# The first projection group in whole fp32 instead of in high and low parts, and a later place for the split of its weights

### What is the reference?

```python
def _moe2_ref(x, w_in, w_out) -> np.ndarray:
    h = x @ w_in                       # 2304 x 512 @ 512 x 2048
    relu6 = np.clip(h + 3.0, 0.0, 6.0)
    g = h * relu6 / 6.0
    return (g @ w_out).astype(np.float32)   # 2304 x 2048 @ 2048 x 512
```

### Which lines change?

The first group (p = 0) of the first chunk is no longer split. TensorE multiplies g_sb and the loaded w_out chunks 0 and 1 directly in fp32, four matmuls in place of twelve. g_hi and g_lo are not made for this group, so their counts start one group later. w_out's chunks 0 and 1 are split last, in the iteration of the last group, and TensorE waits for all of w_lo ahead of the loop. ScalarE splits one pair of w_out chunks per group, always after `relu`; `copy_combine(3)` and `copy_combine(4)` come somewhat earlier in ScalarE's order. One filler matmul stands before the first projection instead of three.

```diff
--- before.py
+++ after.py
@@ -174,7 +174,6 @@
         hi_split, lo_split = sem("w_out_hi_split"), sem("w_out_lo_split")
         h_done, relued, gated = sem("h_done"), sem("relued"), sem("gated")
         first_h, first_relued, first_gated = sem("first_h"), sem("first_relued"), sem("first_gated")
-        first_high, first_low = sem("first_high"), sem("first_low")
         ghi_ready, glo_ready = sem("ghi_ready"), sem("glo_ready")
         fp_done, y_done = sem("fpair_done"), sem("y_done")
         y_copied = [sem("y_copied0"), sem("y_copied1")]
@@ -275,6 +274,10 @@
 
         def wout_chunk(c):
             return wout_sb[c // WROWS][:, c % WROWS, :]
+
+
+
+        SPLIT_ORDER = [c % GC for c in range(2, GC + 2)]
 
         def load_half_heads(eng, src, dst, first_landed, landed):
             for i, done in enumerate((first_landed, landed)):
@@ -440,8 +443,8 @@
             pool.tensor_copy(pick[:, :, 2:4, :], ident[:, :].rearrange("p (j s) -> p j s", s=SLOTS)
                              .unsqueeze(2).broadcast_to([P, QUADS, 2, SLOTS])).then_inc(picked, 1)
 
-            for c in range(GC):
-                pool.wait_ge(hi_split, c + 1)
+            for x, c in enumerate(SPLIT_ORDER):
+                pool.wait_ge(hi_split, x + 1)
                 pool.tensor_sub(w_lo[:, c, :], wout_chunk(c), w_hi[:, c, :].bitcast(f32)).then_inc(lo_split, 1)
 
         @block.scalar
@@ -551,10 +554,6 @@
                 act.activation(u_sb[:, 0, 0:CHUNK], hidden_bank(0, 0, 0), ACT.Relu, bias=3.0).then_inc(first_relued, 1)
                 act.wait_ge(h_done, 1)
                 act.activation(u_sb[:, 0, CHUNK:2 * CHUNK], hidden_bank(0, 0, 1), ACT.Relu, bias=3.0).then_inc(relued, 1)
-                act.wait_ge(first_gated, 1)
-                act.activation(g_hi[:, 0, 0:CHUNK], g_sb[:, 0, 0:CHUNK], ACT.Copy).then_inc(first_high, 1)
-                act.wait_ge(gated, 1)
-                act.activation(g_hi[:, 0, CHUNK:2 * CHUNK], g_sb[:, 0, CHUNK:2 * CHUNK], ACT.Copy).then_inc(ghi_ready, 1)
 
             def out_rows(m):
                 act.wait_ge(y_done, m + 1)
@@ -580,22 +579,19 @@
             copy_combine(0)
             copy_combine(1)
             copy_combine(2)
-            split_high(0)
             first_group()
             relu(1, 1)
             copy_wp(1)
+            copy_combine(3)
             split_high(1)
-            copy_combine(3)
             for n in range(1, FPAIRS):
                 if n == 3:
                     copy_wp(3)
                 high(n, n)
-                relu(n + 1, (n + 1) % FPAIRS)
                 if n == 1:
                     copy_combine(4)
-                for p in {1: (2,), 2: (3, 4)}.get(n, (n + 2,)):
-                    if p < FPAIRS:
-                        split_high(p)
+                relu(n + 1, (n + 1) % FPAIRS)
+                split_high((n + 1) % FPAIRS)
             with act.Fori(1, CHUNKS - 1) as m:
                 chunk(m, False)
             chunk(CHUNKS - 1, True)
@@ -844,20 +840,19 @@
                     dve.wait_ge(ready, 1)
                     dve.scalar_tensor_tensor(out=g_sb[:, 0, halves[i]], in0=u_sb[:, 0, halves[i]], scalar=6.0,
                                              in1=hidden_bank(0, 0, i), op0=ALU.min, op1=ALU.mult).then_inc(done, 1)
-                for i, (ready, done) in enumerate(((first_high, first_low), (ghi_ready, glo_ready))):
-                    dve.wait_ge(ready, 1)
-                    dve.tensor_sub(g_lo[:, 0, halves[i]], g_sb[:, 0, halves[i]], g_hi[:, 0, halves[i]].bitcast(f32))\
-                       .then_inc(done, 1)
 
             def gate(n, p):
 
                 dve.wait_ge(relued, n + 1)
-                wait(dve, glo_ready, n - 3)
+
+                if isinstance(n, int) and n == 4:
+                    dve.wait_ge(fp_done, 1)
+                wait(dve, glo_ready, n - 4)
                 dve.scalar_tensor_tensor(out=g_sb[:, p % 4, :], in0=u_sb[:, p % 2, :], scalar=6.0,
                                          in1=bank[p % 4], op0=ALU.min, op1=ALU.mult).then_inc(gated, 1)
 
             def low(n, p):
-                dve.wait_ge(ghi_ready, n + 1)
+                dve.wait_ge(ghi_ready, n)
                 wait(dve, fp_done, n - 1)
                 dve.tensor_sub(g_lo[:, p % 2, :], g_sb[:, p % 4, :], g_hi[:, p % 2, :].bitcast(f32))\
                    .then_inc(glo_ready, 1)
@@ -1203,21 +1198,24 @@
                                      w[:, c, :], start=(p == 0 and i == 0 and a == 0),
                                      stop=(p == FPAIRS - 1 and i == 1 and a == 2))
 
-                if first:
-
+                if first and p == 0:
                     for i in range(2):
-                        if n == 0 and i == 0:
-                            pe.wait_ge(first_low, 1)
-                        else:
-                            pe.wait_ge(glo_ready, n + 1)
+                        pe.wait_ge((first_gated, gated)[i], 1)
+                        pe.wait_ge(wout_in[0], 16)
+                        ins = pe.matmul(bank[4 + kk][:, :], g_sb[:, 0, i * CHUNK + kk * P:i * CHUNK + (kk + 1) * P],
+                                        wout_chunk(i), start=(i == 0), stop=False)
+                elif first:
+
+                    for i in range(2):
+                        pe.wait_ge(glo_ready, n)
                         product(i, g_hi, w_hi, 0)
                         product(i, g_lo, w_hi, 1)
                     for i in range(2):
-                        pe.wait_ge(lo_split, 2 * p + i + 1)
+                        pe.wait_ge(lo_split, 2 * p + i - 1)
                         ins = product(i, g_hi, w_lo, 2)
                 else:
-                    pe.wait_ge(ghi_ready, n + 1)
-                    pe.wait_ge(glo_ready, n + 1)
+                    pe.wait_ge(ghi_ready, n)
+                    pe.wait_ge(glo_ready, n)
                     for i in range(2):
                         for a, (g, w) in enumerate(((g_hi, w_hi), (g_hi, w_lo), (g_lo, w_hi))):
                             ins = product(i, g, w, a)
@@ -1247,7 +1245,7 @@
             hidden(0, 0, 0)
             hidden(1, 0, 1)
             turn_combine(4)
-            occupy(3, bank[4])
+            occupy(1, bank[4])
 
 
             for p in range(FPAIRS):
@@ -1268,6 +1266,7 @@
                     hidden(4, 0, 4)
                     hidden(5, 0, 5)
                 project_rows(p, 0, p, 1)
+            pe.wait_ge(lo_split, GC)
             with pe.Fori(1, CHUNKS - 1) as m:
                 chunk(m, False)
             chunk(CHUNKS - 1, True)
```

### Where does the old version spend its time?

The page is one execution under the profiler, slowest core; times in us unless marked ns, Lnnn a source line. Parts: engine busy times, 40 slices in busy tenths (PEclk is TensorE's granted clock), DMA queues, the critical chain, the costliest instruction groups (busy, mean ns, idle before and its releaser), DMA issues.

```text
span 421.2 us, 9693 instructions
## 1 busy us (share of the span) xinstructions
PE 411.6 (98%) x3448; PEld 334.2 (79%) x3448; DVE 239.4 (57%) x701; ACT 214.3 (51%) x610; POOL 70.3 (17%) x112
## 2 busy tenths in 40 slices
PE   8799999999999999999999999999999999999996
PEld 7688888888888876536778888888888888888885
DVE  5568888778788887113764444354544444353532
ACT  4878878787687721004864343434344343344341
POOL 2233133233213320202890000000000000000000
PEclk9999999999999999999999999999999999999999
DMA  9968989898789879999701000010101001010101
GB/s 178 254 179 250 259 250 233 252 241 232 210 225 263 255 255 367 387 392 402 291 2 50 1 25 25 2 50 0 50 0 50 0 11 39 0 50 0 50 0 50
DMA packets 75587, 61.36 MB, mean 146 GB/s; under 512 B 57888, under 2 KB 57888, under 8 KB 75552
## 3 DMA queue, kind: packets, MB, share of 16 engines
q1 hardware_dynamic: 73456, 60.37, 48.1%
q10 hardware_dynamic: 2096, 0.52, 0.7%
HBM read 56.16 MB, written 4.72 MB: 145 GB/s over the span
## 4 chain that ended last, share of the span: by engine, by line
PE 91%; ACT 5%; issue 2%; DVE 2%; POOL 0%; POOLq 0%; DVEq 0%; ACTq 0%
PE probs_turned L1202 24%; PE out_turned L1202 23%; PE scores L951 7%; PE probs_turned L960 5%; PE out_turned L976 4%; PE scores L1188 4%; PE routes L1004 4%; PE out_turned L980 3%; PE scores L1125 3%; PE scores L1145 3%; ACT probs L482 3%; PE turns L991 2%; PE turns L913 2%; PE routes L930 1%; PE routes L1032 1%
## 5 line engine op out<-in xcount | busy, mean ns | idle before, releaser
L856 DVE SCALAR_TENSOR_TENSOR g<-u,scores 128x512 f32<-128x512 f32 x71 | 48.8, 688 | 101.7 <-ACT u L541 101.7
L546 ACT ACTIVATE g_hi<-g 128x512 fp32r<-128x512 f32 x71 | 44.9, 633 | 114.7 <-PE out_turned L1202 114.3
L482 ACT ACTIVATE probs<-probs,rowmin 128x128 f32<-128x128 f32 (+1 forms) x160 | 61.9, 391 | 1.3 <-DVE rowmin L638 1.3
L1202 PE MATMUL probs_turned<-w_out_hi,g_hi 128*128 128x512 f32 x144 | 57.2, 397 | 0.5 <-DVE g_lo L862 0.4
L1202 PE MATMUL probs_turned<-w_out_hi,g_lo 128*128 128x512 f32 x144 | 56.1, 390 | 0.0
L1202 PE MATMUL out_turned<-w_out_hi,g_lo 128*128 128x512 f32 x144 | 56.1, 389 | 0.0
L1202 PE MATMUL out_turned<-w_out_hi,g_hi 128*128 128x512 f32 x144 | 56.0, 389 | 0.0
L862 DVE TENSOR_TENSOR g_lo<-g,g_hi 128x512 fp32r<-128x512 f32 x71 | 53.6, 755 | 3.8 <-ACT g_hi L546 3.8
L1202 PE MATMUL probs_turned<-w_out_lo,g_hi 128*128 128x512 f32 x144 | 55.5, 395 | 0.0
L1202 PE MATMUL out_turned<-w_out_lo,g_hi 128*128 128x512 f32 x144 | 54.7, 389 | 0.0
L541 ACT ACTIVATE u<-scores 128x512 f32<-128x512 f32 x71 | 41.3, 582 | 0.9 <-PE scores L1188 0.9
(11 more groups left out here) (162 smaller groups left out, 647.2 us busy)
## 6 DMA issues: line engine op xcount, KB each, us to landing
weight_ring<-in_moe_w_dram SPq DMA_DIRECT2D x30, 1024.0 KB, 7.8
out_dram<-y SPq DMA_DIRECT2D x18, 256.0 KB, 2.0
v_in<-in_v_dram SPq DMA_DIRECT2D x16, 256.0 KB, 4.4
weight_ring<-in_moe_w_in_dram SPq DMA_DIRECT2D x8, 512.0 KB, 13.1
weight_ring<-in_moe_w_out_dram SPq DMA_DIRECT2D x8, 512.0 KB, 13.6
q_in<-in_q_dram SPq DMA_DIRECT2D x15, 256.0 KB, 4.5
k_in<-in_k_dram SPq DMA_DIRECT2D x14, 256.0 KB, 4.5
weight_extra<-in_moe_w_dram SPq DMA_DIRECT2D x2, 1024.0 KB, 7.3
```

Of the source, the lines that this page charges most:

```text
L482: act.activation(probs[0:R, m % 2, h, :], probs[0:R, m % 2, h, :], ACT.Exp, bias=rowmin[0:R, m % 2, h:h + 1], scale=-1.0, accum_out=rsum[0 ...
L546: act.activation(g_hi[:, p % 2, :], g_sb[:, p % 4, :], ACT.Copy).then_inc(ghi_ready, 1)
L856: dve.scalar_tensor_tensor(out=g_sb[:, p % 4, :], in0=u_sb[:, p % 2, :], scalar=6.0, in1=bank[p % 4], op0=ALU.min, op1=ALU.mult).then_inc( ...
L1202: return pe.matmul(bank[4 + kk][:, :], g[:, p % 2, i * CHUNK + kk * P:i * CHUNK + (kk + 1) * P], w[:, c, :], start=(p == 0 and i == 0 and ...
```

### How long did it take before?

| | before |
|---|---|
| time, median of 3 runs | 423.29 us (423.26 to 423.38) |
| profiled execution: its time, its span | 423.05 us, 421.2 us |
| TensorE (PE) busy | 411.6 us, 98% of the span |
| VectorE (DVE) busy | 239.4 us, 57% |
| ScalarE (ACT) busy | 214.3 us, 51% |
| GpSimd (POOL) busy | 70.3 us, 17% |
| first projection of the first chunk starts at | 199.71 us |
| chain that ended last | PE 91%, ACT 5%, issue 2%, DVE 2% |

### What was expected?

TensorE was taken to set the pace, through its projections' start, length and waits for g_lo. The sum was 423.29 - 0.15 (head) + 0.3 (seventh-group stall) = 423.4 us, range 422.7 to 424.0.

### Did it help?

About level: a run takes 0.26% less time than it did.

| | before | after |
|---|---|---|
| time, median (lowest to highest) of 20 runs each | 423.19 us (422.43 to 425.04) | 422.30 us (421.61 to 423.72) |
| ratio after / before | | 0.9974, 95% interval 0.9964 to 0.9983 |
| the same from a second set, 17 and 12 runs | 423.37 us | 422.70 us; 0.9984, 0.9971 to 0.9997 |
| span of the profiled execution | 421.2 us | 420.1 us |
| VectorE, g_lo: 71 instructions | 53.6 us, 755 ns each | 50.8 us, 716 ns each |

The change makes the kernel faster by 0.2 to 0.3%, 0.7 to 1.1 us. The forecast was 423.4 us and no change that counts.

The account below looks back on a forecast made before the run.

Parts of the forecast that it names:

- a small loss later in the chunk: First chunk, seventh group: g_lo ends near 222.0 us, TensorE wants it at about 221.7, a stall of about 0.3 us.
- a small gain at the head: First group's projections: 0.7 us gained by the earlier start, 0.55 lost by longer products, together 0.1 to 0.2 us gained.
- The start of the first projection 0.7 us earlier: First group: without the split of g and with one filler, first fp32 matmul at about 199.0 instead of 199.71 us.
- Four whole products in place of twelve split ones 0.55 us longer: First group on TensorE: split products of both halves about 2.9 us, four whole ones 3.44 us, 0.55 lost.
- What ScalarE and VectorE no longer have to do was hidden but for the start: First group: the work ScalarE and VectorE drop was hidden, so it gains nothing beyond the earlier start.
- The price of a low part of g under GpSimd's work: VectorE's g_lo in the first chunk: 1.70 us while GpSimd subtracts, 0.97 where GpSimd stops in the middle.
- The seventh group: First chunk: GpSimd works until about 226 us; g_lo ends near 222.0 instead of 221.46, stalling TensorE about 0.3 us.
- The fifth group: First chunk: named only as a group where TensorE already has a stall from g_lo; no change entered in the sum.
- The wait for all low parts ahead of the loop is met: TensorE ahead of the loop: the wait for all 16 low parts comes at about 227.4 us and should be met.

### Why was the prediction wrong?

What was changed: whole fp32 products for the first group, so that the projections can start earlier, and a slower, later order of w_out's splits. The measured gain is 0.2 to 0.3% (ratios 0.9974 and 0.9984); the forecast was no change, with a small loss later in the chunk that would eat a small gain at the head.

The main cause of the gain is a stall of TensorE of 0.59 us ahead of the fifth group that the change took away. It came from VectorE's subtraction for the low part of g. Both it and GpSimd's subtraction for the low part of w_out read two operands from the SBUF. VectorE's waits until the GpSimd subtraction under way is over, and ends 0.55 us after that: 1.47 us before and 0.85 us after, against 0.68 us when GpSimd reads nothing. The step from the fourth group to the fifth is 3.54 us before and 2.95 us after.

Point by point:

- The start of the first projection 0.7 us earlier: right, 0.69 us.
- Four whole products in place of twelve split ones 0.55 us longer: right, 4.00 against 3.46 us from the first projection to the next piece of work, the second compact. Part of that is luck: less the 0.47 us of hidden matmuls among them, the split products took 2.99 us where 2.9 was reckoned with, and the whole ones 3.53 where it was 3.44, and the two misses cancel. The stretch up to the second compact gains 0.15 us, as forecast; with whole products and one filler but the old order of the splits the gain there was the same 0.15 us. Filler matmuls count one for one: with two of them put back everything came 0.42 to 0.45 us later.
- What ScalarE and VectorE no longer have to do was hidden but for the start: right for TensorE's groups, but it shifts when ScalarE splits w_out, and through that GpSimd's phase.
- The price of a low part of g under GpSimd's work: this is the step that failed. The 1.70 us of one of them was read as what it costs whenever GpSimd subtracts, and the 0.97 us of another as a case where GpSimd stops in the middle. Two terms of the sum came from that price, and both were wrong: a new stall of 0.3 us in the seventh group, which didn't come, and a stall in the fifth group that was taken to stay, and went. In truth both durations are the rest of one GpSimd subtraction of 1.29 us plus 0.55 us.
- The seventh group: GpSimd was at work there, as said, until 225.8 us. Its low part of g took 0.99 us and ended 0.2 us before TensorE needed it, so the term of 0.3 us measured nothing.
- The fifth group: its stall of 0.59 us was mentioned only in passing, as something the kernel "already has", and its change was put at nothing. This is the larger of the two misses: without the 0.3 us alone the sum would have been 423.14 us, still inside the range. With GpSimd held back by 0.4 and 0.8 us, the changed kernel's fifth low part took 1.21 and 1.59 us and the second chunk began 0.37 and 0.72 us later, in the second case as late as in the kernel before (30.10 against 30.13 us); with 1.2 us the fifth low part took 0.71 us and its group was in time. With GpSimd writing zeros and reading nothing in the kernel before each took 0.68 to 0.69 us and the stall was gone.
- Why the phase changed: one pair of w_out per group makes GpSimd run dry and start again when ScalarE, which follows TensorE, hands it the next pair. From there on GpSimd's two subtractions per group, one of them lengthened to 1.74 us by the wait for VectorE, last about as long as a group (2.98 us), so every later low part meets GpSimd in nearly the same place: 0.85, 1.09, 0.99, 0.96 and 0.90 us. That pace put into the kernel before, with nothing else, took away the stall and brought 0.65 us of the 0.75.
- The wait for all low parts ahead of the loop is met: right, with 0.5 us to spare. With GpSimd 1.2 us later it cost 1.18 us.

The sum should have been 423.29 - 0.15 - 0.59 = 422.55 us; the medians were 422.30 and 422.70. The first set's gain of 1.1 us is more than the 0.75 us that the traces explain; what makes the rest is not shown, and 0.75 us lies within its interval.

That the pace is needed for the gain isn't shown: with whole products and the old order and pace the stall was gone too, in both traces, since GpSimd then began 0.3 to 0.5 us later and fell into a harmless phase (the second chunk began at 29.32 and 29.43 us, against 30.13 before). The times of that kernel show no gain (1.0001, 0.9986 to 1.0016); the traces do. Whether it would stall when w_out lands earlier no trace shows.

### What carries over to other kernels?

When two engines contend by waiting for each other's whole instructions, as VectorE and GpSimd do here, the cost isn't a rate: it is the rest of the instruction under way plus a fixed part, so take it from the start times of both and redo it for every new schedule. Before a change is priced, list the stalls the old trace has on the critical engine and ask of each whether the change moves either side of it; here a stall of 0.6 us was worth four times the 0.15 us that the change was about. And look at what an engine's start hangs on: GpSimd, started anew by a pair that follows TensorE's groups, began the fifth group's work at 14.19 us in two traces, though w_out had landed 0.9 us apart; where it ran freely from w_out's landing, the third pair began at 6.82 in one trace and 7.05 in the other.

### What was not expected of the hardware?

- VectorE's subtraction of two SBUF operands ended 0.545 to 0.555 us after the end of the GpSimd subtraction that it met, 86 times in 13 traces; alone it takes 0.68 us. So it took up to 1.83 us, when it began in the last 0.03 us of one and was held until the end of the next. GpSimd's next subtraction, where it follows at once, then takes 1.72 to 1.79 instead of 1.29 us. Both kinds of waits are shown as busy time of the waiting engine and not as idle time, so no view of waits has them.
- A GpSimd instruction that only writes doesn't hold it up: 0.69 us in the middle of two fills.
- The gate, with one operand in the PSUM, took 0.67 to 0.69 us under a GpSimd subtraction.
